# One stage of a three-stage kernel: exponents copied directly, weight pieces a group later, exponentials ahead of copies, a multiply on GpSimd

## The diff under test

The second half's exponents of the first batch are copied directly too, from two queues, and the store to `part_rows` follows them. Weight piece i is fetched, split high and split low one group later, so the eighth is fetched at the end of the mixer's tiles and split behind the last copy of `xT` (ScalarE) and the routing tables (GpSimd). From the third tile on, ScalarE takes the first exponential before the copies of k and the second between the copies of k and q. The last multiply of x (`divided`) goes from VectorE to GpSimd for all but the last two tiles; there it stands behind the masks of the tile two later, and `kw` behind it. The routing's keys are made in other tiles: c = 2 (start), 5 (keys) and the next batch's 0 (first compare), but for the last batch's 2, 3 and 4.

```diff
...
         EXPONENTS = 4 * 16
-        FIRST_EXPONENTS = 6 * 16
+        FIRST_EXPONENTS = 6 * 16, 8 * 16
 
...
 
-        def first_columns(eng, j, done):
+        def first_columns(eng, half, j, done):
             for par in range(2):
                 row = par * DP + j * NP
-                eng.dma_start(exp_l[0][row:row + NP, :].bitcast(F32),
-                              parts[par:H:2, 2 + j, 0:SPAN].bitcast(F32)).then_inc(done, 16)
+                eng.dma_start(exp_l[half][row:row + NP, :].bitcast(F32),
+                              parts[par:H:2, 2 + j, half * SPAN:(half + 1) * SPAN].bitcast(F32)).then_inc(done, 16)
 
-        def first_rows(eng, j):
+        def first_rows(eng, half, j):
             for par in range(2):
                 row = par * DP + H + j
-                eng.dma_start(exp_r[0][row:row + 1, :, :].bitcast(F32),
-                              parts[par:H:2, j, 0:SPAN].bitcast(F32)).then_inc(exp_in[0], 16)
+                eng.dma_start(exp_r[half][row:row + 1, :, :].bitcast(F32),
+                              parts[par:H:2, j, half * SPAN:(half + 1) * SPAN].bitcast(F32)).then_inc(exp_in[half], 16)
 
...
             sp.wait_ge(parts_hi, 1)
-            first_rows(sp, 0)
+            first_rows(sp, 0, 0)
             sp.wait_ge(parts_hi, 2)
-            first_columns(sp, 0, exp_in[0])
+            first_columns(sp, 0, 0, exp_in[0])
             load_out_gates(0, 1, 1)
...
 
-            weights(0)
-            sp.wait_ge(rows_step, ALL_ROWS)
-            sp.dma_start(part_rows.rearrange("j r t -> r j t"), parts[:].bitcast(F32)).then_inc(parts_out, 16)
 
...
                     sp.wait_ge(exp_const, 4)
+                    sp.wait_ge(parts_hi, 3)
+                    first_rows(sp, 1, 0)
+                    sp.wait_ge(parts_hi, 4)
+                    first_columns(sp, 1, 0, exp_in[1])
+                    sp.wait_ge(rows_step, ALL_ROWS)
+                    first_columns(sp, 1, 1, exp_in[1])
+                    sp.dma_start(part_rows.rearrange("j r t -> r j t"), parts[:].bitcast(F32)).then_inc(parts_out, 16)
+                elif g == RING - 1:
                     sp.wait_ge(parts_out, 16)
-                    load_exponents(0, 1)
+                    next_exponents(g)
                 elif g % RING == RING - 1 and g // RING + 2 < G // RING:
...
                 if g % RING == 0 and g > 0:
-                    weights(g // RING)
+                    weights(g // RING - 1)
+            weights(G // RING - 1)
             for g in range(G - 2, G):
...
             pool.wait_ge(rows_step, C_LO)
-            first_columns(pool, 1, columns_in)
+            first_columns(pool, 0, 1, columns_in)
             pool.wait_ge(wg_zero, 1)
...
 
+            def split(i):
+                pool.wait_ge(pieces.hi_ok, i + 1)
+                pieces.split_lo(True, i, 0, W_in).then_inc(pieces.ok, 1)
+
+            def divided(g):
+                u, i = g % RING, g // RING
+                pool.wait_ge(fin_step, g * 6 + 6)
+                if g >= RING:
+                    pool.wait_ge(x_stored[u], i * 16)
+                    pool.wait_ge(xt_pe, g - RING + 1)
+                nc.gpsimd.tensor_tensor(xt[u][:, 0:DM].rearrange("p (h d) -> p h d", h=H), yn[:],
+                                        rden[:, :].unsqueeze(2).broadcast_to([P, H, D]), ALU.mult).then_inc(y_ok, 1)
+
+            def scaled_keys(b, c):
+
+                g, u, i = tile_of(b, c)
+                pool.wait_ge(tile_in[u], (i + 1) * LOADS)
+                old = before_it(b, c, RING)
+                pool.wait_ge(kw_free, RING + (states_through(*old) if old else 0))
+                nc.gpsimd.tensor_tensor(kw[u][:, :, 0:D], k_in[u][:, :, 0:D],
+                                        spread(eZ, g, H, D), ALU.mult).then_inc(kw_ok, 1)
+
             def body(b, c):
...
                     pool.wait_ge(cols_step, 6)
-                if c < NCH - 1:
-                    pool.wait_ge(tile_in[u], (i + 1) * LOADS)
-                    old = before_it(b, c, RING)
-                    pool.wait_ge(kw_free, RING + (states_through(*old) if old else 0))
-                    nc.gpsimd.tensor_tensor(kw[u][:, :, 0:D], k_in[u][:, :, 0:D],
-                                            spread(eZ, g, H, D), ALU.mult).then_inc(kw_ok, 1)
-
+                if c < NCH - 1 and g < 2:
+                    scaled_keys(b, c)
                 for par in range(2):
...
                                             pattern=[[0, NP], [1, P]], channel_multiplier=-1).then_inc(masked_ok, 1)
+                if g >= 2:
+                    divided(g - 2)
+                if c < NCH - 1 and g >= 2:
+                    scaled_keys(b, c)
                 if 0 < c < NCH - 1:
...
                                             spread(carry, g, NP, 2 * VP), ALU.mult).then_inc(kept_ok, 1)
-                if u == RING - 1:
-
-                    pool.wait_ge(pieces.hi_ok, i + 1)
-                    pieces.split_lo(True, i, 0, W_in).then_inc(pieces.ok, 1)
+                if three_beside(g, u):
+                    split(i - 1)
                 if b == 0 and c == 2:
...
             tables.by_gpsimd(pool)
+            split(G // RING - 1)
 
...
                 dve.wait_ge(th_ok, g + 1)
+                if g >= 1:
+                    dve.wait_ge(y_ok, g)
                 nc.vector.scalar_tensor_tensor(out=yn[:], in0=o_th[u][:], scalar=1.0, in1=num[:, :, :, 0:D].rearrange("p n r d -> p (n r) d"),
...
                 nc.vector.reciprocal(rden[:], den[:]).then_inc(fin_step, 1)
+                if g < G - 2:
+                    return
                 dve.wait_ge(fin_step, g * 6 + 6)
...
 
+            def keys_of(b):
+                return bass.ds(b * NCH, NCH), NCH, b * KEY_STEPS
+
             def body(b, c):
...
                     low_parts(1)
-                if b == 0:
-                    if c == 4:
-                        tables.early_by_vector(dve)
-                    return
-                whole, at = bass.ds(b * NCH - NCH, NCH), b * KEY_STEPS - KEY_STEPS
-                if c == 2:
+                if b == 0 and c == 4:
+                    tables.early_by_vector(dve)
+                if b > 0 and c == 2:
                     dve.wait_ge(tables.early, 4)
                     dve.wait_ge(lg_ok, b * NCH)
-                    tables.choose_start(dve, whole, NCH, at)
-                elif c == 3:
-                    tables.choose_keys(dve, whole, NCH, at)
-                elif c == 4:
-                    tables.first_compare(dve, tables.ramp1[:, :], whole, NCH, at)
+                    tables.choose_start(dve, *keys_of(b - 1))
+                if b > 0 and c == (5 if b < B - 1 else 3):
+                    tables.choose_keys(dve, *keys_of(b - 1))
+                if b > 1 and c == 0:
+                    tables.first_compare(dve, tables.ramp1[:, :], *keys_of(b - 2))
+                if b == B - 1 and c == 4:
+                    tables.first_compare(dve, tables.ramp1[:, :], *keys_of(b - 1))
 
...
             act.wait_ge(rows_step, A_LO)
-            first_rows(act, 1)
+            first_rows(act, 0, 1)
             out_gate(0, 0, 0)
...
 
+            def split(i):
+                act.wait_ge(pieces.stage_in[0], i * UPS + UPS)
+                pieces.split_hi(True, i, 0, W_in).then_inc(pieces.hi_ok, 1)
+
             def transposed(g, u):
...
 
+            def weights_of(g, u, par):
+                act.wait_ge(e_pe, g * 2 + par + 1)
+                nc.scalar.activation(W[u][:, par], pE[par], ACT.Exp).then_inc(w_ok, 1)
+
             def body(b, c):
...
                     out_gate(g, u, i)
+                if g == 2:
+                    act.wait_ge(rows_step, ALL_ROWS)
+                    first_rows(act, 1, 1)
+                if g >= 2:
+                    weights_of(g, u, 0)
                 if three_beside(g, u):
...
                 nc.scalar.copy(kT[u][0:TWO], pTK[0:TWO]).then_inc(kt_ok, 1)
+                if g >= 2:
+                    weights_of(g, u, 1)
                 act.wait_ge(qt_pe, g + 1)
...
                     out_gate(g, u, i)
-                for par in range(2):
-                    act.wait_ge(e_pe, g * 2 + par + 1)
-                    nc.scalar.activation(W[u][:, par], pE[par], ACT.Exp).then_inc(w_ok, 1)
+                if g < 2:
+                    weights_of(g, u, 0)
+                    weights_of(g, u, 1)
                 next_out_gates(g, u)
-                if u == RING - 1:
-
-                    act.wait_ge(pieces.stage_in[0], i * UPS + UPS)
-                    pieces.split_hi(True, i, 0, W_in).then_inc(pieces.hi_ok, 1)
+                if three_beside(g, u):
+                    split(i - 1)
                 if g >= 2:
...
                 transposed(g, g % RING)
+            split(G // RING - 1)
 
...
                 if c % RING == 0:
-                    pe.wait_ge(exp_in[half], b * EXPONENTS + (EXPONENTS if half else FIRST_EXPONENTS))
+                    pe.wait_ge(exp_in[half], b * EXPONENTS + FIRST_EXPONENTS[half])
```

## The computation

```python
def _attn_ref(q, k, v, i_gate, f_gate, o_gate):          # B, H, S, D = 4, 8, 768, 40
    for t in range(S):
        m_new = np.maximum(f_gate[:, :, t] + m, i_gate[:, :, t])
        f_stab = np.exp(f_gate[:, :, t] + m - m_new)
        i_stab = np.exp(i_gate[:, :, t] - m_new)
        m = m_new
        C = f_stab[..., None, None] * C + i_stab[..., None, None] * np.einsum('bhd,bhe->bhde', vt, kt)
        n = f_stab[..., None] * n + i_stab[..., None] * kt
        h_tilde = np.einsum('bhde,bhe->bhd', C, qt)
        denom = np.maximum(np.abs(np.einsum('bhd,bhd->bh', n, qt)[:, :, None]), 1.0)
        y[:, :, t] = h_tilde / denom / (1.0 + np.exp(-o_gate[:, :, t]))
# then x = y as (3072, 320)
# _moe_ref: logits = x @ w_gate; each of 8 experts takes 384 tokens, greatest logits first;
#           out[mask] = np.maximum(x[mask] @ w1[e], 0) @ w2[e]
# _moe2_ref: h = x @ w_in; out = elu(h) @ w_out          # w_in 320x2048, w_out 2048x320
```

## The kernel as it stood

| what | value |
|---|---|
| time, median of 3 (lowest to highest) | 794.23 us (794.07 to 795.14) |
| the profiled execution: its own time, its span | 794.11 us, 792.4 us |
| busy in the span: TensorE, VectorE, ScalarE, GpSimd | 96%, 66%, 59%, 50% |
| 20 to 152 us (132 us): TensorE, VectorE, ScalarE, GpSimd busy | 120.89, 108.39, 74.21, 76.63 us |
| 20 to 152 us: mean granted TensorE clock, DMA share | 0.97, 0.93 |
| the last scores of the mixer begin | 142.18 us |
| the routing stage's first matmul (L1901) begins | 151.93 us |
| xt, 128x320: VectorE's multiply (L499), 21 of them, mean | 607 ns |
| kw, 128x320: GpSimd's multiply (L381), 15 of them, mean | 803 ns |

### Profiler output for the unedited kernel

One profiled execution on the slowest core, in us unless ns is written; L12 is line 12 of the kernel. 1 busy time (PEld: TensorE's weight loads), 2 busy tenths in 40 slices (PEclk: granted clock), 3 DMA queues, 4 the chain that ended last, 5 costly groups with the idle time before them and its releaser, 6 DMA issues.

```text
span 792.4 us, 18425 instructions
## 1 busy us (share of the span) xinstructions
PE 761.1 (96%) x6783; PEld 699.6 (88%) x6783; DVE 523.2 (66%) x1430; ACT 470.1 (59%) x1010; POOL 393.7 (50%) x468
## 2 busy tenths in 40 slices
PE   9899999999999999999999999999999999999995
PEld 8777777778789898999999899989999999999894
DVE  8679898778687678647765866586577656441431
ACT  7466665324277628763884588277728853892673
POOL 7456656544227525660655176336525660773233
PEclk9899999999999999999999999999999999999998
DMA  9999999144103121211221122202121111221000
GB/s 126 174 196 192 181 174 177 60 127 125 56 26 89 51 72 43 65 55 51 62 61 62 35 67 65 73 26 64 51 72 50 57 59 48 72 58 36 1 1 25
DMA packets 137777, 61.17 MB, mean 77 GB/s; under 512 B 104472, under 2 KB 135960, under 8 KB 137688
## 3 DMA queue, kind: packets, MB, share of 16 engines
q1 hardware_dynamic: 113368, 48.66, 26.5%
q0 software_dynamic: 2464, 7.89, 3.1%
q10 hardware_dynamic: 21856, 3.45, 3.0%
HBM read 51.67 MB, written 8.26 MB: 76 GB/s over the span
## 4 chain that ended last, share of the span: by engine, by line
PE 66%; ACT 6%; DVE 4%; issue 2%; POOL 1%; DMA 1%; ACTq 0%; SPq 0%; POOLq 0%
PE bank L1968 7%; PE bank L2063 7%; PE bank L1969 7%; PE bank L1975 7%; PE bank L2065 6%; PE bank L2064 6%; PE bank L1977 3%; PE bank L1976 3%; PE bank L2021 3%; PE bank L2023 3%; PE bank L2022 3%; PE bank L1901 2%; PE bank L2009 2%; PE bank L2006 1%; ACT unit L1821 1%
## 5 line engine op out<-in xcount | busy, mean ns | idle before, releaser
L1360 POOL TENSOR_TENSOR gl_lo<-unit,gl_hi 128x384 fp32r<-128x384 f32 x128 | 130.4, 1019 | 267.3 <-ACT gl_hi L1837 267.2
L2063 PE MATMUL bank<-Wo_hi,gl_hi 128*128 128x320 f32 x384 | 124.7, 325 | 0.6 <-POOL gl_lo L1360 0.6
L2065 PE MATMUL bank<-Wo_hi,gl_lo 128*128 128x320 f32 x384 | 118.6, 309 | 0.0
L2064 PE MATMUL bank<-Wo_lo,gl_hi 128*128 128x320 f32 x384 | 118.4, 308 | 0.0
L1801 ACT ACTIVATE hid_hi<-bank 128x384 fp32r<-128x384 f32 x64 | 31.4, 491 | 129.7 <-PE bank L1977 129.7
L1635 DVE SCALAR_TENSOR_TENSOR unit<-bank,unit 128x384 f32<-128x384 f32 x104 | 57.8, 556 | 73.7 <-ACT bank L1830 73.7
L1818 ACT ACTIVATE unit<-bank 128x384 f32<-128x384 f32 x128 | 62.2, 486 | 49.2 <-PE bank L1977 39.9
L1968 PE MATMUL bank<-x_hi,Wi_hi 128*128 128x384 f32 x224 | 80.2, 358 | 2.4 <-DVE unit L1638 1.6
L1969 PE MATMUL bank<-x_hi,Wi_lo 128*128 128x384 f32 x224 | 75.7, 338 | 0.0
L2063 PEld LDWEIGHTS bank<-Wo_hi,gl_hi 128*128 128x128 f32 x384 | 72.5, 189 | 3.1 <-POOL gl_lo L1360 3.1
L1638 DVE TENSOR_TENSOR unit<-unit,bank 128x384 f32<-128x384 f32 x128 | 70.9, 554 | 4.4
(11 more groups left out here) (303 smaller groups left out, 2044.7 us busy)
## 6 DMA issues: line engine op xcount, KB each, us to landing
stage<-in_moe_w_dram SPq DMA_DIRECT2D x32, 320.0 KB, 2.9
stage<-in_moe_w_dram SPq DMA_DIRECT2D x32, 256.0 KB, 2.6
stage<-in_moe_w_dram SPq DMA_DIRECT2D x96, 64.0 KB, 2.4
k_in<-in_k_dram SPq DMA_DIRECT2D x24, 160.0 KB, 4.4
q_in<-in_q_dram SPq DMA_DIRECT2D x24, 160.0 KB, 4.7
v_in<-in_v_dram SPq DMA_DIRECT2D x24, 160.0 KB, 4.1
x_rows<-xt SPq DMA_DIRECT2D x24, 160.0 KB, 3.6
o_in<-in_o_gate_dram ACTq DMA_DIRECT2D x21, 160.0 KB, 4.3
```

Of the source, the lines that this page charges most:

```text
L1360: nc.gpsimd.tensor_tensor(gl_lo[:, b, :], ex[:, b, :], gl_hi[:, b, :].bitcast(F32), ALU.subtract).then_inc(gl_ok, 1)
L2063: nc.tensor.matmul(acc[j][:, 0:DM], gl_hi[:, f % RG, t_], Wo_hi[:, f, :], start=(f == 0), stop=False)
L2064: nc.tensor.matmul(acc[j][:, 0:DM], gl_hi[:, f % RG, t_], Wo_lo[:, f, :], start=False, stop=False)
L2065: return nc.tensor.matmul(acc[j][:, 0:DM], gl_lo[:, f % RG, t_], Wo_hi[:, f, :], start=False, stop=(f == NF2 - 1))
```

## Expected

TensorE, in a loop with the other engines, was taken to pace the mixer at 5.35 us a tile; 4.5 us gained against 2.5 and 2 lost came out about even, 793.4 us, range 789.5 to 797.

## Measured

Run time went up by 0.84%.

The changed kernel takes 801.62 us (median of 4 runs, 800.79 to 803.27), the kernel before 794.68 us beside it (794.07 to 795.56): a ratio of 1.0084, with a 95% interval of 1.0067 to 1.0101. It is slower by 6.9 us. The profiled execution of the changed kernel took 800.83 us and has a span of 799.1 us, 6.7 us over that of before.

A forecast was written before the change was run, and what follows sets the result against it.

The forecast's parts named there:

- The exponents (4.5 us gained): Start of the mixer: direct copies end TensorE's 2.76 us wait and its 10.63 us tile, gaining 4.5 us.
- x on GpSimd (2.5 us lost): Mixer tiles: x comes some 0.5 us late where TensorE has no wait today, losing 2.5 us over 20 tiles.
- Where TensorE waits today that is about even: Mixer tiles where TensorE already waits for x: GpSimd's multiply behind the second mask, 0.80 instead of 0.61 us, costs about nothing.
- strongest way to slower: Mixer loop: x on GpSimd late in every tile, 0.35 us more each, 7 us in all, giving 798 us.
- The late eighth piece (2 us lost): End of the mixer: the eighth piece's split lasts until 153.1 us, so the routing's first matmul comes about 2 us later.
- Keys in other tiles: Mixer tiles: VectorE gains half a microsecond in each but mostly waits for scores anyway, so this gives little.

## Review

### Why the prediction was wrong

The forecast was 793.4 us, about even with before and more likely faster than slower; measured were 801.6 us, 6.9 us slower. The main cause is the multiply of x on GpSimd behind both masks: the last 17 tiles of the mixer take 97.6 us instead of 91.3, 6.3 us more. With that one multiply moved ahead of the masks, still on GpSimd, the 17 tiles took 91.6 us in the profiled execution. The median followed only to 799.7 us. Part of that is a second limit, the weight pieces that ScalarE waits for (11.9 us in all in that trace, against 3.4); what the slower of those executions lost is not shown. With the pieces cut to an eighth in both kernels, x back on VectorE is worth 7.3 us (801.4 to 794.2).

In the terms of the forecast's sum: 4.5 us gained, 2.5 and 2 lost, about even. In the profiled executions: 5.0 gained of which 2.6 went back, 6.3 and 2.8 lost, 6.7 us slower. The two steps that failed are the small price of x on GpSimd and the gain of the exponents taken as kept.

**The exponents (4.5 us gained): right in place, wrong in the sum.** Up to the tile behind them 5.0 us were gained, slow matmuls included. But the step from there to the end of the mixer failed: the forecast's sum takes what is gained at tile 3 as kept. Over the next three tiles 2.6 us went back: the tiles come 5.0 us sooner to a weight piece that ScalarE must split in order, the piece is split only 2.5 us sooner than the one due at that place before (at 42.70 instead of 45.23 us), and ScalarE stands 3.1 us before it. With the direct copies alone on the old kernel the gain was wholly lost (798.2 us against 795.4), as a 0.5 us wait for a piece grew to 4.4 us. The profile of before gave a sign of it: the DMA engines had a busy share of 0.93 over the mixer, and from 20 to 150 us they moved 166 to 170 GB/s in the old kernel and in every variant that loads whole pieces. That their rate is what makes the piece late was not tested by itself; with x on VectorE and pieces of an eighth one wait of 3.4 us for a piece was left.

**x on GpSimd (2.5 us lost): the mechanism was named, the size was wrong.** The forecast put the multiply behind the second mask and held: "Where TensorE waits today that is about even". That is the failing step. TensorE's waits for x went from 11 and 6.5 us to 16 and 12.9 us. The length of the multiply was right (0.80 us forecast, 0.80 on the mean from 36 to 142 us); its place was not, as with the place ahead of the masks the waits for GpSimd's x fell to 3.8 us. The chain is seen in one tile of the changed kernel (timeline, 113 to 124 us):

```profile
118.53 0.59 ACT L685 COPY kT<-bank 104x512 f32<-104x512 f32 x1
...
119.02 0.60 ACT L670 ACTIVATE W<-bank 128x512 f32<-128x512 f32 x1
...
119.78 0.64 POOL L410 TENSOR_SCALAR_AFFINE_SELECT W<-W 128x512 f32<-128x512 f32 x1 [0.43 <-ACT W L670]
...
120.00 1.22 DVE L1005 SCALAR_TENSOR_TENSOR cmp<-hi,ramp 128x762 bf16<-128x762 f32 x1
...
120.38 1.42 POOL L388 TENSOR_TENSOR xt<-yn,rden 128x320 f32<-128x320 f32 x1
...
121.94 0.52 PE L831 MATMUL bank<-ident,xt 128*128 128x128 f32 x3 [1.24 <-POOL xt L388]
```

Copy of k, second exponential, second mask, multiply, transposes: each begins as the one before it ends (the records overlap by up to 0.1 us) or later, though the reciprocal that the multiply needs too was done at 120.08 us, ahead of the mask; TensorE stands 1.24 us at the end, 0.8 on the mean of the 16 waits. In 6 of the 22 multiplies GpSimd waited for the reciprocal instead, 0.3 us each. The multiply takes 1.42 us in this tile and in one other, and 0.72 us in the other 20; in these two the routing's first compare, which the change moved into this place, runs on VectorE meanwhile. So the compare adds to two tiles, and the mask is what makes x late in most. The forecast's "strongest way to slower", x late in every tile and 0.35 us more a tile, is what came about: 0.37 us a tile over 17 tiles. It was priced nearly right and given too small a chance; its total of 798 us was too low as the other two terms came out worse as well.

**Why putting x back is not enough.** With x back on VectorE and all else changed, the kernel still took 800.6 us, 5.2 over the kernel before beside it. Undisturbed tiles were as short as before (from tile 8 to tile 14 it is 32.1 us, against 32.5), but ScalarE waited 7.6 us for pieces, and of the 2.9 us that the traced execution was ahead of the changed kernel at the last scores, 2.4 were lost in the experts. With x on VectorE and the pieces cut to an eighth the kernel took 794.2 us, even with before; with the pieces cut and x on GpSimd 801.4 us. So the place of x decides the changed kernel's pace, and behind it stand the pieces, which swallow a good part of what another place gives back.

**The late eighth piece (2 us lost): right.** The routing begins 1.7 us later behind the last scores. In the profiled execution another 1.1 us was lost in the routing behind that idle time, where the granted clock was lower for a few microseconds; the forecast did not have that, and it did not come in every variant with the late piece. With the pieces in their old groups 2.6 us of these 2.8 went away, and the direct exponents landed late instead, with 802.9 us in all.

**Keys in other tiles, exponentials first: no gain seen.** The forecast gave little to both. With x on VectorE the undisturbed tiles are hardly shorter than before (the 32.1 us above). Neither of the two was run alone, so what each does is not shown.

### What to carry to other kernels

When a wait is taken out of a stage whose DMA engines are busy nine tenths of the time, ask which transfer is due next and who waits for it in order: here the wait moved there, and a wait of 0.5 us for a weight piece became one of 4.4. When work goes from a busy engine to an idle one, read where in that engine's list it lands; what counts is the last thing it then waits for, here a mask that waits for an exponential, and not the idle share. If undoing the suspected part changes little, undo the next limit along with it before the suspicion is dropped.

### What the runs showed of the hardware

In the changed kernel a multiply on GpSimd of 128x320 elements took 0.72 us, and 1.42 us beside a compare on VectorE that took 1.22 us (two tiles); the same compare took 0.95 us in the kernel before, on the mean of three. A product of gate and numerator on VectorE took 0.48 us in most tiles and 0.99 us at 62.31 us, beside two masks of GpSimd that took 1.47 us. The Trainium skill, page "SBUF — State Buffer", section "Who interferes with whom", says that a VectorE instruction with two inputs in SBUF contends with a GpSimd instruction that reads SBUF; the trace agrees, with 0.70 us more for the multiply.

The granted clock of TensorE was 0.63 of full speed on the mean of 158 to 162 us in the changed kernel (both levels, 1.2 and 2.4 GHz, fall into that stretch), behind three microseconds in which TensorE was busy for 0.93; fourteen matmuls took 4.25 us there and 2.69 us in the kernel before. With x ahead of the masks TensorE waited the same 2.07 us at that place, and the fourteen took 2.69 us: the same wait did not always cost the clock. Of the five kernels with that wait two show the slow matmuls (4.25 and 4.24 us) and three do not (2.67 to 2.69). One line of TensorE's timeline, 140 to 170 us, of the changed kernel and then of the one with x ahead of the masks:

```profile
157.48 4.25 PE L1947 MATMUL bank<-Wi_hi 128*128 128x384 f32 x14 [2.07 <-PEq L899]
```

```profile
152.41 2.69 PE L1947 MATMUL bank<-Wi_hi 128*128 128x384 f32 x14 [2.07 <-PEq L899]
```
